# Strassen's seven products for the up projections, token blocks through all experts, and a down projection with tokens on partitions

### Which function is being tuned?

```python
def _moe_ref(x, w_gate, w1, w2):
    N, D = x.shape
    E = w_gate.shape[1]
    logits = x @ w_gate
    logits = logits - logits.max()
    P = np.exp(logits)
    for _ in range(8):
        P /= P.sum(1, keepdims=True) + 1e-09
        P /= P.sum(0, keepdims=True) + 1e-09
        P *= N / E
    out = np.zeros((N, D), dtype=np.float32)
    for e in range(E):
        h = np.maximum(x @ w1[e], 0.0)
        ye = h @ w2[e]
        out += P[:, e:e + 1] * ye
    return out

def _moe2_ref(x, w1, w2, w3, w_out):
    h = np.maximum(np.maximum(x @ w1, x @ w2), x @ w3)
    return h @ w_out
```

### What does the change do?

x, each expert's weights and each product are taken as 2 x 2 blocks: 256 input features x 256 hidden columns is one step ("unit") with 768 tokens, and its up product is formed from 7 half-size products (Strassen's scheme in Winograd's form: M1 to M7, each 2 contraction tiles x 3 passes of 384 columns) in place of 8. The sums of weights that this needs are made on GpSimd for every unit, the sums of x on VectorE for every block; sums of products come about by accumulation in PSUM, three copies by ScalarE and three additions by VectorE. The order is turned: three blocks of 768 tokens each go through all 8 experts and then through the maxout layer, so all weights are loaded and split three times. The down product of an expert has the hidden activations as stationary operand and 512 columns of weights as moving operand; the routing weight is then a scalar per partition, applied when the result is added up. Between experts and maxout layer of a block, the sums are turned on TensorE (four transposes for each of 6 tiles), and seven operands of x are made anew. The first expert steps start in turn 11 of the attention, when six tiles are there (before: when three are). The gate's logits are a plain float32 product of 8 columns for each tile. The loops are unrolled.

```diff
+        def expert_step(u, n):
+            d = [("d", n, t) for t in TILES] if n is not None else [None] * TPB
+            prep1 = [("w1a", u + 1)], [("w1s", u + 1)]
+            prep2 = [("w2", down_after(u))]
+            steps = [("m", u, 1), *prep1[0], d[0], ("m", u, 5), d[1], ("m", u, 2), ("c", u, "11"), d[2], *prep1[1], ("lo", u, "11"),
+                     ("m", u, 6), d[3], ("m", u, 3), ("c", u, "12"), d[4], *prep2, ("lo", u, "12"),
+                     ("m", u, 7), ("c", u, "22"), d[5], ("load1", u + 3), ("lo", u, "22"), ("m", u, 4), ("c", u, "21"), ("lo", u, "21"),
+                     ("load2", down_after(u) + 2)]
+            return [x for x in steps if x is not None]
+
+        def maxout_step(u, n, parts, first, last):
...
+            steps = ([("m", u, 1)] if first else []) + [*prep, ("m", u, 5), ("m", u, 2), ("c", u, "11"), *d[0], ("m", u, 6), ("lo", u, "11"), *prep_s,
+                     ("m", u, 3), ("c", u, "12"), *d[1], *prep2, ("m", u, 7), ("lo", u, "12"), ("c", u, "22")]
+            steps += [] if last else [("m", u + 1, 1)]
+            steps += [("load1", u + 3), ("lo", u, "22"), ("m", u, 4), ("c", u, "21"), ("lo", u, "21")]
...
+            n = b * DOWNS + UPS_E - 1
+            for i, t in enumerate(TILES):
+                order += [("d", n, t)] + ([("turn", b, TILES[i - 1])] if i else [])
+            order += [("turn", b, TILES[-1]), ("xt", 2 * b + 1)] + [("xh", 2 * b + 1, name) for name in XH]
...
+                    if b < NB - 1 and not more:
...
+                        step = mixed + [("xh", 2 * b + 2, name) for name in XH]
...
         @block.gpsimd
+            def sum_weights(u):
+                nc.gpsimd.tensor_tensor(s1, a21, a22, ALU.add).then_inc(w_summed, 1)
+                nc.gpsimd.tensor_tensor(s3, a11, a21, ALU.subtract).then_inc(w_summed, 1)
+                pool.wait_ge(w_summed, 4 * u + 1)
+                nc.gpsimd.tensor_tensor(s2, s1, a11, ALU.subtract).then_inc(w_summed, 1)
+                pool.wait_ge(w_summed, 4 * u + 3)
+                nc.gpsimd.tensor_tensor(s4, a12, s2, ALU.subtract).then_inc(w_summed, 1)
...
         @block.vector
+            def sum_x(i):
...
+                nc.vector.tensor_tensor(t1, b12, b11, ALU.subtract).then_inc(t_ready, 1)
+                dve.wait_ge(t_ready, 4 * i + 1)
+                nc.vector.tensor_tensor(t2, b22, t1, ALU.subtract).then_inc(t_ready, 1)
+                nc.vector.tensor_tensor(t3, b22, b12, ALU.subtract).then_inc(t_ready, 1)
+                dve.wait_ge(t_ready, 4 * i + 2)
+                nc.vector.tensor_tensor(t4, b21, t2, ALU.subtract).then_inc(t_ready, 1)
...
+            def add_corner(u, c):
...
+                if c == "11":
+                    dve.wait_ge(m_done[2], u + 1)
+                    dve.wait_ge(r1_copied, u + 1)
+                    ins = nc.vector.tensor_tensor(dst, y_bank, r_sb[:, u % 2, :], ALU.add)
...
+            def add_tile(n, t):
...
+                    ins = nc.vector.scalar_tensor_tensor(row, y, prob[:, m, e:e + 1], row, ALU.mult, ALU.add)
+                ins.then_inc(acc_done, 1)
...
         @block.tensor
+            def product(u, i):
+                slot, at = u % 2, PLACE[i]
+                dst = {1: x_bank(u), 2: y_bank, 3: z_bank, 4: x_bank(u), 5: z_bank, 6: x_bank(u), 7: x_bank(u)}[i]
...
+                elif i == 6:
+                    pe.wait_ge(r1_copied, u + 1)
+                elif i == 3:
+                    pe.wait_ge(m5_copied, u + 1)
+                elif i == 7:
+                    pe.wait_ge(r2_copied, u + 1)
+                elif i == 4:
+                    pe.wait_ge(corner["22"], u + 1)
...
+                opens = i in (1, 2, 5)
+                for kt in range(2):
+                    cols = slice(kt * P, (kt + 1) * P)
+                    w_hi, w_lo = w1c[:, slot, HI, at, cols], w1c[:, slot, LO, at, cols]
+                    nc.tensor.matmul(dst, w_hi, xc[:, at, kt, HI, :], start=opens and kt == 0, stop=False, skip_group_check=True)
+                    nc.tensor.matmul(dst, w_hi, xc[:, at, kt, LO, :], start=False, stop=False, skip_group_check=True)
+                    last = nc.tensor.matmul(dst, w_lo, xc[:, at, kt, HI, :], start=False, stop=kt == 1, skip_group_check=True)
+                last.then_inc(m_done[i], 1)
+
+            def down(n, t):
...
+                for ft in range(2):
+                    cols = slice(ft * D, (ft + 1) * D)
+                    a_hi, a_lo = h_sb[:, slot, HI, ft, tok], h_sb[:, slot, LO, ft, tok]
+                    nc.tensor.matmul(dst, a_hi, w2c[:, slot, HI, cols], start=ft == 0, stop=False)
+                    nc.tensor.matmul(dst, a_hi, w2c[:, slot, LO, cols], start=False, stop=False)
+                    last = nc.tensor.matmul(dst, a_lo, w2c[:, slot, HI, cols], start=False, stop=ft == 1)
+                last.then_inc(y_done, 1)
+
+            def turn_rows(b, t):
...
+                for kt in range(KT):
+                    cols = slice(kt * P, (kt + 1) * P)
+                    last = nc.tensor.transpose(banks[:, 6 + nth % 2, cols], tile_row(b, t)[:, cols], ident[:, :])
+                last.then_inc(acc_turned, 1)
```

More of the change, by code:

```diff
@@ L155, in build @@
[L155 to L168, removed]
@@ L187, in per_block @@
             return ap.unsqueeze(2).to_broadcast([P, GROUP, BLOCK])
[L203 to L215, removed]
@@ L235, in build, with up_of, down_of @@
[L235 to L239, removed]
+        def up_of(u):
+            b, s = divmod(u, UPS)
+            if s < UPS_E:
+                return b, "e", s // QUARTS, s % QUARTS
+            return b, "m", (s - UPS_E) % 3, (s - UPS_E) // 3
+        def down_of(n):
+            b, s = divmod(n, DOWNS)
+            if s < UPS_E:
+                return b, "e", s // QUARTS, s % QUARTS
+            return b, "m", None, s - UPS_E
@@ new lines, in build, with turn, stage @@
+        XH = ("11", "T1", "21", "T2", "22", "T3", "T4")
+        XH_PLACE = {"11": 0, "T1": 3, "21": 1, "T2": 4, "22": 6, "T3": 5, "T4": 2}
+        XH_PRODUCT = {"11": 1, "T1": 5, "21": 2, "T2": 6, "22": 3, "T3": 7, "T4": 4}
+        XH_POOL = ("21", "22", "T3")
+        XH_DVE = ("11", "T1", "T2", "T4")
+        order = [(stage[0], int(stage[1])) for stage in
+                 "q0 k0 x1 q1 x1 s0 k1 e0 x2 q2 n0 s1 k2 e1 n1 x5 t0 s2 e2 n2 v0 t1 x4 v1 x1 t2 q3 x2 v2 k3 x2".split()]
+        def turn(m):
+            def stage(name, n, first=TPC):
+                return [(name, n)] if first <= n < NT else []
+            return (stage("q", m), stage("e", m - 2), stage("n", m - 2), stage("v", m - 4), stage("g", m - 5, 0), stage("k", m),
+                    stage("t", m - 3), stage("s", m - 1))
@@ new lines, in build @@
+        for m in range(TPC + 1, 10):
+            for part in turn(m):
+                order += part
+            if m == 8:
+                order += [("w1a", 0), ("w1s", 0)]
+        parts = turn(10)
+        order += parts[0] + [("xt", 0), ("xh", 0, "11")] + parts[1] + [("xh", 0, "T1")] + parts[2] + parts[3] + [("xh", 0, "21")] + parts[4] \
+            + [("xh", 0, "T2")] + parts[5] + [("xh", 0, "22"), ("xh", 0, "T3")] + parts[6] + [("xh", 0, "T4")] + parts[7]
+        fill = [x for s in range(EARLY_STEPS) for x in expert_step(s, s - 1 if s else None)]
@@ new lines, in build, with fill_some @@
+        pe_units = sum(x[0] in "md" for x in fill)
+        slots = 5 * 11
+        filled = [0, 0]
+        def fill_some():
+            filled[0] += 1
+            some = []
+            while fill and filled[1] < pe_units * filled[0] // slots + 1:
+                x = fill.pop(0)
+                some.append(x)
+                filled[1] += x[0] in "md"
+            while fill and fill[0][0] not in "md":
+                some.append(fill.pop(0))
+            return some
+        for m in range(11, NT + 5):
+            for part in turn(m):
+                order += part
+                if part and part[0][0] in "qvkts":
+                    order += fill_some()
@@ new lines, in build, with with_sinkhorn @@
+        order += fill
+        def with_sinkhorn(step, s):
+            if s == EARLY_STEPS:
+                extra = {2: [("gmax", 0)], 4: [("gmax", 1)], 6: [("gmax", 2)], 8: [("gmax", 3)], 11: [("gmax", 4)]}
+            else:
+                it = 2 * (s - EARLY_STEPS - 1)
+                extra = {0: [("rows", it)], 2: [("cols", it)], 5: [("colsd", it)], 6: [("rows", it + 1)], 8: [("cols", it + 1)],
+                         11: [("colsd", it + 1)]}
+            got, units = [], 0
+            for x in step:
+                got.append(x)
+                if x[0] in "md":
+                    got += extra.pop(units, [])
+                    units += 1
+            assert not extra
+            return got
@@ new lines, in build, with x_bank, x_bank_before @@
+        order += [("d", LAST_N, t) for t in TILES]
+        work = [x for x in order if x[0] != "x"]
+        assert len(work) == len(set(work))
+        early_units = EARLY_STEPS + 1
```

(214 more changed lines are left out.)

1092 lines of the change are left out of this document (441 added, 651 removed).

### What does the profiler show before the change?

How to read it: one execution, slowest core, us unless ns; L and a number is a source line. 1 busy time by engine, 2 the same in 40 slices (tenths; PEclk the granted TensorE clock), 3 DMA queues, 4 the chain that set the end, 5 groups by cost and what they waited for, 6 DMA issues and landing times.

```text
span 1989.8 us, 33088 instructions
## 1 busy us (share of the span) xinstructions
PE 1980.6 (100%) x12345; PEld 1955.2 (98%) x12345; DVE 766.7 (39%) x1521; ACT 378.1 (19%) x658; POOL 202.4 (10%) x102
## 2 busy tenths in 40 slices
PE   9999999999999999999999999999999999999999
PEld 8999999999999999999999999999999999999998
DVE  5555544333333333333333333333333344333333
ACT  5432111111111111111111111111111122211111
POOL 3111101010101010101010101010101010101000
PEclk9999999999999999999999999999999999999999
DMA  9411021011001100110011101100111010100001
GB/s 208 97 49 43 22 57 33 24 33 33 32 11 33 33 32 11 33 33 32 11 33 33 32 11 33 33 32 11 33 33 32 11 32 11 32 11 21 0 32 64
DMA packets 101771, 68.87 MB, mean 35 GB/s; under 512 B 59088, under 2 KB 82272, under 8 KB 101728
## 3 DMA queue, kind: packets, MB, share of 16 engines
q1 hardware_dynamic: 101728, 68.26, 12.4%
HBM read 63.46 MB, written 4.79 MB: 34 GB/s over the span
## 4 chain that ended last, share of the span: by engine, by line
PE 98%; DVE 1%; ACT 0%; issue 0%; POOL 0%; POOLq 0%
PE p_h L262 16%; PE p_y L262 16%; PE p_h L264 16%; PE p_h L263 16%; PE p_y L263 16%; PE p_y L264 16%; PE p_h L825 1%; PE p_h L845 1%; PE p_y L860 1%; PE p_h L944 0%; PE p_h L832 0%; PE p_y L894 0%; DVE probs L588 0%; DVE small L586 0%; ACT probs L424 0%; DVE small L593 0%
## 5 line engine op out<-in xcount | busy, mean ns | idle before, releaser
L262 PE MATMUL p_h<-x_sb,wt 128*128 (+1 forms) x1824 | 611.0, 335 | 0.5 <-DVE x_sb L601 0.5
L264 PE MATMUL p_h<-x_sb,wt 128*128 (+1 forms) x1824 | 609.6, 334 | 0.0
L263 PE MATMUL p_h<-x_sb,wt 128*128 (+1 forms) x1824 | 609.4, 334 | 0.0
L609 DVE SCALAR_TENSOR_TENSOR tt<-p_h,pb 128x384 f32<-128x384 f32 x336 | 187.4, 558 | 878.6 <-PE p_h L264 878.1
L262 PE MATMUL p_y<-h_sb,wt 128*128 128x384 f32 x1536 | 516.9, 336 | 0.9 <-DVE acc L630 0.9
L264 PE MATMUL p_y<-h_sb,wt 128*128 128x384 f32 x1536 | 513.3, 334 | 0.0
L263 PE MATMUL p_y<-h_sb,wt 128*128 128x384 f32 x1536 | 513.2, 334 | 0.0
L448 ACT ACTIVATE h_sb<-tt 128x384 fp32r<-128x384 f32 x384 | 201.9, 526 | 1282.4 <-DVE tt L609 1148.3
L262 PEld LDWEIGHTS p_h<-x_sb,wt 128*128 128x128 f32 x1824 | 342.4, 188 | 1.8 <-issue 0.7
L263 PEld LDWEIGHTS p_h<-x_sb,wt 128*128 128x128 f32 x1824 | 342.3, 188 | 0.7
L264 PEld LDWEIGHTS p_h<-x_sb,wt 128*128 128x128 f32 x1824 | 342.3, 188 | 0.0
(11 more groups left out here) (95 smaller groups left out, 803.0 us busy)
## 6 DMA issues: line engine op xcount, KB each, us to landing
raw<-in_moe_w SPq DMA_DIRECT2D x73, 512.0 KB, 3.5
pb<-p_scratch SPq DMA_DIRECT2D x48, 192.0 KB, 4.6
out<-acc SPq DMA_DIRECT2D x18, 256.0 KB, 2.0
rows_q<-in_q SPq DMA_DIRECT2D x16, 256.0 KB, 4.5
rows_k<-in_k SPq DMA_DIRECT2D x16, 256.0 KB, 4.4
rows_v<-in_v SPq DMA_DIRECT2D x16, 256.0 KB, 3.5
raw<-in_moe_w_out SPq DMA_DIRECT2D x3, 512.0 KB, 3.3
rows_q<-in_q SPq DMA_DIRECT2D x4, 128.0 KB, 3.4
```

The costliest lines, as they stand in the source:

```text
L262: nc.tensor.matmul(dst, s_hi, m_hi, start=start and n == 0, stop=False)
L263: nc.tensor.matmul(dst, s_hi, m_lo, start=False, stop=False)
L264: last = nc.tensor.matmul(dst, s_lo, m_hi, start=False, stop=stop and n == len(terms) - 1)
L609: ins = nc.vector.scalar_tensor_tensor(tt[:, ft % 2, :], src, 0.0, pb[:, chunk(c)], ALU.max, ALU.mult)
```

### How fast was the old version?

| | |
|---|---|
| time, median (range) | 1991.72 us (1991.65 to 1991.77) |
| span of the profiled execution | 1989.8 us |
| the profiled execution's own time | not recorded apart from its span; the three times above are of other executions |
| TensorE matmul busy | 1980.6 us (100%), 12345 instructions |
| VectorE, ScalarE, GpSimd busy | 766.7 (39%), 378.1 (19%), 202.4 us (10%) |
| chain that ended last | PE 98%, DVE 1%, everything else under 1% |
| granted TensorE clock | 9 (90% or more) in all 40 slices |
| DMA | 68.87 MB, mean 35 GB/s; 94% busy in the first 2.5% of the span |

### Did it help?

The kernel now needs 0.68% more time.

The kernel with the change takes 2005.38 us (median; 2004.06 to 2005.84) beside 1991.68 us for the kernel before: a ratio of 1.0068, 95% interval [1.0054, 1.0082]. It is slower by 13.7 us, where 1918 us was forecast.

The account below looks back on a forecast made before the run. TensorE was taken to set the time, through its number of matmuls and new idle time: 1991.7 - 127.5 + 11.6 + 24 + 7 + 8 + 3 = 1918 us, between 1892 and 1955, with chance 0.94 of being faster.

Parts of the forecast that it names:

- 127.5 us saved by 738 matmuls fewer: Expert up product and maxout layer: Strassen's scheme removes 576 of 4608 and 162 of 1296 matmuls, at 0.173 us each.
- 11.6 us of transposes: 72 added transposes keep TensorE busy for 11.6 us, priced from 72 like them.
- 42 us of idle time: New TensorE idle time: 24 us experts to maxout, 7 maxout to next block, 8 GpSimd in maxout, 3 attention.
- the steady stretch: Expert steps: 42 x 0.173 + 36 x 0.23 = 15.5 us each, other engines some 9 us, no steady stall.
- the down product with 512 columns: Experts' down product: 4608 matmuls, 796 us, become 3456 of 512 columns, 0.23 us apart, 795 us: no change.
- The rival that it named: All 123 steps: copies and additions release PSUM banks late, 1 us each, giving 2041 us; no separate chance given.
- the passage from experts to maxout layer: After a block's last down tile: addition, transposes, copy, four VectorE sums, low part; about 8 us, three times, 24 us.
- 8 us for GpSimd in the maxout layer: First three maxout units: GpSimd 26 us against 21.8 us of matmuls; up to 4 us a block, partly hidden.
- 3 us for the attention: Attention turns 4 to 10 lose their filler while DMA is 97% busy: 3 us idle.
- 3.5 us for the change of block: From maxout layer to next block: a shorter chain, about 3.5 us twice, 7 us.
- The gate's smaller product is taken as even: Gate's logits: the changed, smaller product is assumed to cost no more or less time than before.

### Why was the prediction wrong?

The forecast was 1918 us: 127.5 us saved by 738 matmuls fewer, against 11.6 us of transposes and 42 us of idle time. Measured were 2005.4 us. The main cause of the slower time: the saved matmuls are real, but the new order makes TensorE wait in places that the old order covered. Its idle time rose from 9.2 to 91.9 us, by 82.7 us instead of 42, and its busy time fell by only 69.6 us instead of 116; so the span grew by 13.1 us.

- **Right: what bounds the kernel, and the steady stretch.** The forecast said that a matmul of 384 columns is worth 0.173 us, that the down product with 512 columns comes out even, and that an expert step of 15.5 us has no stall. In 332 us of experts TensorE was busy for 332 us, and six matmuls of 512 columns took 1.39 us, 0.232 each, where 0.23 was used. The rival that it named, PSUM banks released late in every step (2041 us), didn't come about either. A step takes 15.66 us, and the same work took 16.64 us before (96 matmuls, 0.1733 each): over 96 steps about 94 us are saved, 6 less than forecast.
- **Right in size, in part by luck: the passage from experts to maxout layer.** The forecast had 8 us idle per block (its links add up to 7.3); it is 9.0 us. But four sums and a low part were priced at 1.1 us each. Three of them take 0.96 us, and the two that run beside GpSimd take 2.6 us; the last addition and transposes, priced at 0.6 us each, hardly leave TensorE idle (0.4 us) and make up for part of that. With GpSimd's share on this way reduced to 8 of 384 columns these two fell to 0.98 and 0.94 us, the gap from 8.6 to 5.4 us, and the kernel took 1992.6 us. The Trainium skill, "SBUF — State Buffer", section "SBUF: two separate sides", says that VectorE (with two SBUF inputs, against a GpSimd instruction that reads SBUF) and GpSimd take a shared pair of ports as an exclusive lock, for the whole instruction. The trace agrees: a VectorE step of 0.31 us lasted 2.26 us beside a GpSimd instruction of 2.40 us that had begun just before it. Without the transposes and new operands of this way the kernel took 1958.9 us: the three of them cost 46.5 us, 15.5 a block, where idle time and transposes were forecast at 12.
- **Right in size by luck: 8 us for GpSimd in the maxout layer.** TensorE waited 7.8 us there for weight parts that GpSimd makes. The forecast's reason was that GpSimd has the new operands of x to make besides; but with these operands left out the waits were 7.6 us. By its own sum, 26 us of GpSimd work beside 21.8 us of matmuls, that should have left none: the operands are 2304 elements per partition, 5.4 us of the 26.
- **Wrong: no term for the Sinkhorn steps.** The old order hid them wholly (150.0 of 150 us busy). The new one gives TensorE the column sums two units (a product or a down tile each) after VectorE's row part, and VectorE starts that part late, held by GpSimd. TensorE lost 14.8 us of idle time there, and the clock was 0.97. With the column sums two units later, and nothing else changed, the kernel took 1991.1 us, 14.2 us less: 7.1 us of idle time went, and the clock was 1.00. What the hold by GpSimd alone cost there was not tried.
- **Wrong: 3 us for the attention.** TensorE's idle time up to 150 us rose from 5.9 to 20.9 us. Its largest wait, for a bank that VectorE's copy of the logits freed late, isn't the cause by itself: with that copy given to ScalarE the kernel took 2002.4 us, 2.9 us less and within the spread, for other waits stepped in and the clock up to 150 us fell from 0.95 to 0.92. What bounds the front is open. DMA is full only up to 50 us; the largest share, 7.6 us idle, lies between 50 and 75 us, where DMA is 59% busy and VectorE 19.0 of 25 us, with the sums and operands of x of the first block in front of the copies that TensorE waits for. That these are the cause is argued; no run moved them.
- **Wrong: 3.5 us for the change of block.** It is 7.0 us (3.8 and 3.2), twice. The forecast overlooked that the sums of x are queued on VectorE ahead of the corner (a sum of products) that TensorE waits for. Moving them earlier, together with two other moves, shortened the 3.8 us to 1.0 in the trace, with no gain that could be measured.
- **Wrong: the busy time.** "The gate's smaller product is taken as even" failed: the float32 product kept TensorE busy for 18.8 us, the old one for 9.8 with its 18 small transposes. And the forecast had no term for the clock. Its mean was 0.981, and 75 us were granted at 1.2 GHz, mostly after idle stretches. By the trace 49 us of that fell on running matmuls, which is some 22 us lost, an estimate from their spacing of 0.32 us beside 0.174; useless matmuls in the passages and changes of block took away some 27 us of half clock and gained 0.7 us, within the spread, for most of what they took away lay in the gaps. The transposes came to 10.9 us (11.6 forecast).

These make up the miss of 87 us. Of it 41 are idle time: 82.7 us more instead of 42, of which 15.1 lie in the attention (3 forecast), 14.8 in the Sinkhorn steps (none), 27 in the passages (24), 14 at the changes of block (7) and 7.8 in waits for GpSimd's weight parts (8). The other 46 are busy time: 9 for the logits, about 22 for the clock, about 6 for the expert steps; the rest is not told apart. The steps that failed are three: the list of idle places, which counted what the diff adds and not what the old order used to hide; the matmuls' price, taken at 2.4 GHz throughout, with the gate's product put at nothing; and the price of VectorE's work, taken from a trace in which GpSimd was busy for 10% of the span and not 62%.

### What carries over to other kernels?

Where the bounding engine is full, its saved work is only the first half of a forecast; the second half is a list of every place where the new order makes it wait for a chain on other engines, the places included that the old order covered. Price such a chain with the neighbours that it will have: VectorE's additions of two SBUF operands cost 0.96 us alone and 2.6 us beside GpSimd. A wait that heads the list need not be worth its length: taking away one of 10.5 us gave 2.9 us, within the spread, since other waits and a lower clock came in its place, and taking away one of 8.8 us gave 14.2 us, in part since the matmuls behind it were granted the higher clock too.

### What did the runs show of the hardware?

- VectorE and GpSimd lengthen each other: a GpSimd addition of 256 columns took 0.74 us alone and 1.45 us at 656 to 661 us, beside VectorE's low parts. VectorE's additions with one operand in PSUM stayed at 0.54 to 0.75 us in the whole trace.
- The clock fell to 1.2 GHz in the five long gaps of 3.8 and 8.6 us, while TensorE stood still; around each of them it was 1.2 GHz for 10.2 us, part of it with matmuls running (3.1 us of it behind the first gap of 8.6 us). Behind a gap that useless matmuls filled to 0.7 us it was 1.00.
